# The second expert's low weight parts formed by VectorE, and a wait of each tile on its own expert

**Trace summary.** The page is one execution under the profiler, slowest core; times in us unless marked ns, Lnnn a source line. Parts: engine busy times, 40 slices in busy tenths (PEclk is TensorE's granted clock), DMA queues, the critical chain, the costliest instruction groups (busy, mean ns, idle before and its releaser), DMA issues.

```text
span 1537.4 us, 23921 instructions
## 1 busy us (share of the span) xinstructions
PE 1499.7 (98%) x7626; PEld 1264.3 (82%) x7627; DVE 471.5 (31%) x751; ACT 425.4 (28%) x715; POOL 205.0 (13%) x291
## 2 busy tenths in 40 slices
PE   8999889999899999999999999999999999999998
PEld 8788868888778888878888888888888888888887
DVE  4777712224354242324412112122121121211211
ACT  5554412224344243323321121211212112112121
POOL 3323350110000110321101001010010110100000
PEclk9999799999999999999999999999999999999999
DMA  5663651114263241123310010000100001001000
GB/s 111 164 178 83 213 158 42 49 43 139 71 231 113 85 156 46 52 85 112 92 35 14 7 38 18 28 15 14 35 14 35 14 14 35 14 8 37 5 28 15
DMA packets 97194, 101.74 MB, mean 66 GB/s; under 512 B 41048, under 2 KB 65112, under 8 KB 97120
## 3 DMA queue, kind: packets, MB, share of 16 engines
q1 hardware_dynamic: 85872, 71.60, 15.5%
q0 software_dynamic: 5920, 19.40, 4.4%
q10 hardware_dynamic: 5328, 9.70, 1.7%
HBM read 71.32 MB, written 29.36 MB: 65 GB/s over the span
## 4 chain that ended last, share of the span: by engine, by line
PE 91%; POOL 2%; DVE 2%; issue 2%; ACT 2%; DMA 1%; ACTq 0%; DVEq 0%; POOLq 0%; SPq 0%
PE banks L921 85%; PE banks L1139 2%; PE banks L1128 1%; PE banks L1201 1%; POOL w_lo L591 1%; POOL prob L575 1%; PE banks L983 1%; PE banks L968 0%; ACT prob L782 0%; PE banks L1042 0%; PE banks L1021 0%; ACT xrow L742 0%; DMA orow<-ys,cur_idx 0%; DVE junk L1295 0%; ACT w_hi L830 0%
## 5 line engine op out<-in xcount | busy, mean ns | idle before, releaser
L921 PE MATMUL banks<-xt_hi,gv_hi 128*128 128x512 f32 (+1 forms) x864 | 329.3, 381 | 0.1
L921 PE MATMUL banks<-xt_hi,gv_lo 128*128 128x512 f32 (+1 forms) x864 | 326.4, 378 | 0.0
L921 PE MATMUL banks<-xt_lo,gv_hi 128*128 128x512 f32 (+1 forms) x864 | 326.2, 378 | 0.0
L1555 DVE TENSOR_TENSOR hm<-hm,banks 128x512 f32<-128x512 f32 (+1 forms) x108 | 71.1, 659 | 554.6 <-PE banks L921 554.1
L921 PEld LDWEIGHTS banks<-xt_hi,gv_lo 128*128 128x128 f32 x864 | 162.5, 188 | 30.5
L921 PEld LDWEIGHTS banks<-xt_hi,gv_hi 128*128 128x128 f32 x864 | 162.6, 188 | 30.0 <-issue 0.5
L921 PEld LDWEIGHTS banks<-xt_lo,gv_hi 128*128 128x128 f32 x864 | 162.7, 188 | 29.5
L900 ACT ACTIVATE hm<-banks 128x512 f32<-128x512 f32 (+1 forms) x108 | 62.0, 574 | 361.4 <-PE banks L921 355.1
L921 PE MATMUL banks<-o_hi,ht_hi 128*128 128x512 f32 x408 | 159.1, 390 | 0.9 <-DVE ht_lo L1557 0.8
L921 PE MATMUL banks<-o_lo,ht_hi 128*128 128x512 f32 x408 | 158.9, 389 | 0.0
L921 PE MATMUL banks<-o_hi,ht_lo 128*128 128x512 f32 x408 | 158.8, 389 | 0.0
(11 more groups left out here) (201 smaller groups left out, 1838.4 us busy)
## 6 DMA issues: line engine op xcount, KB each, us to landing
raw_a<-in_moe_w SPq DMA_DIRECT2D x48, 256.0 KB, 4.5
raw_b<-in_moe_w SPq DMA_DIRECT2D x48, 256.0 KB, 5.5
ys<-yrow ACTq DMA_DIRECT2D x37, 256.0 KB
x_in<-in_x SPq DMA_DIRECT2D x32, 256.0 KB, 4.5
w_raw<-in_moe_w SPq DMA_DIRECT2D x32, 256.0 KB, 4.2
x<-xrow SPq DMA_DIRECT2D x32, 256.0 KB, 4.2
out<-orow SPq DMA_DIRECT2D x32, 256.0 KB, 2.3
raw_gv<-in_moe_w_gate SPq DMA_DIRECT2D x10, 256.0 KB
```

The lines of the kernel that those rows point to most:

```text
L921: return pe.matmul(o, lhs, rhs, start=start, stop=stop)
L1555: dve.tensor_tensor(hm[:, 0:n * P], hm[:, 0:n * P], bank[1][:, 0:n * P], ALU.mult).then_inc(hmul, 1)
```

**Timings so far.**

| what | us |
|---|---|
| time, median of 3 | 1538.74 |
| span of the profiled execution | 1537.4 |
| TensorE (PE) busy | 1499.7 (98%) |
| VectorE (DVE) busy | 471.5 (31%) |
| ScalarE (ACT) busy | 425.4 (28%) |
| GpSimd (POOL) busy | 205.0 (13%) |

**Computes.**

```python
logits = xn @ en.T / tau
expert_idx = np.argmax(logits, axis=1)
...
for e in range(E):
    mask = expert_idx == e
    ...
    h = np.maximum(x[mask] @ w1[e], 0.0)
    out[mask] = gate_w[mask, None] * (h @ w2[e])
```

**Patch.** GpSimd no longer writes the low parts of expert 1; VectorE writes four of them in the turn of tile 0, after the low part of tile 1's rows, and four in the turn of tile 1, after that of tile 2's rows. They count on w_low in place of w_pool. A new row of the table of tiles holds each tile's expert, and TensorE waits for 8 parts per earlier expert and those of its own that it needs; tile 1 has no wait on w_pool. The other counts are shifted to suit.

```diff
-                    sp.wait_ge(w_low, e * HC + (c + 1 - 2 * HC))
+                    sp.wait_ge(w_low, e * HC + (c + 1 - HC))
...
-            for c in range(2):
-                expert1_low(c)
-
             for k in range(4):
                 q = slice(QT[k], QT[k + 1])
                 pool.wait_ge(rt, RT_POS + (2 * k + 1))
...
             for t in range(4):
                 gather(t, t)
-            for c in range(2, HC):
-                expert1_low(c)
...
-                between = pe.value_load(tile_tab[0:1, 0, bass.ds(t, 1)], min_val=0, max_val=E - 2)
+                expert = pe.value_load(tile_tab[0:1, 4, bass.ds(t, 1)], min_val=0, max_val=E - 1)
...
                     if not first:
-                        pe.wait_ge(w_low, between * HC + (2 * q + 2))
-                    if fixed(t, 1):
-                        pe.wait_ge(w_pool, 2 * q + 2)
+                        pe.wait_ge(w_low, expert * HC + (2 * q + 2))
...
             did(dve.tensor_tensor(te["new"][:, 1:MT], te["f"][:, 1:MT], te["f"][:, 0:MT - 1], ALU.subtract))
+            did(dve.tensor_copy(tile_tab[:, 4, 0:MT], te["f"][:, 0:MT]), False)
...
+            def expert1_low(c):
+
+                dve.wait_ge(w1_high, c + 1)
+                dve.tensor_tensor(w_lo[:, 1, c, :, :].rearrange("p a f -> p (a f)"),
+                                  w_raw[:, 1, c, :, :].rearrange("p a f -> p (a f)"),
+                                  w_hi[:, 1, c, :, :].rearrange("p a f -> p (a f)").bitcast(F32),
+                                  ALU.subtract).then_inc(w_low, 1)
...
                 x_low(t + 1, r + 1)
-                if not (first or fixed(t, 1)):
+                if first or fixed(t, 1):
+                    for c in range(HC // 2 * t, HC // 2 * (t + 1)):
+                        expert1_low(c)
+                else:
                     half_split(dve, todo, low_part, 1)
```

More of the change, by code:

```diff
@@ L52, in build @@
     QT = (0, 9, 18, 26, NT)
-    RT_OH, RT_POS, RT_ROW, RT_TABS, RT_SHIFT, RT_DONE = 5, 20, 31, 39, 44, 47
+    RT_OH, RT_POS, RT_ROW, RT_TABS, RT_SHIFT, RT_DONE = 5, 20, 31, 40, 45, 48
     assert (B, NI, KD, NP, NG, NT) == (8, 4, 4, 4, 2, 34) and F1 == CW and F2 == 12 * P and E == 8
@@ L94, in build @@
         row_of = keep.new("row_of", [P, MT + 1], I32)
-        tile_tab = keep.new("tile_tab", [1, 4, 48], I32)
+        tile_tab = keep.new("tile_tab", [1, 5, 48], I32)
         cur_idx = keep.new("cur_idx", [P, 8], I32)
@@ L467, in _ @@
                 for c in range(HC):
-                    sp.wait_ge(w_low, e * HC + (c + 1 - 2 * HC))
+                    sp.wait_ge(w_low, e * HC + (c + 1 - HC))
                     load_chunk(e, c, raw(c), raw_s[c])
-            n = HC * (E - 2)
+            n = HC * (E - 1)
             for j in range(2):
@@ L640, in _ @@
                     gather(t, t % 4)
-            pool.wait_ge(w_low, HC * (E - 1))
+            pool.wait_ge(w_low, HC * E)
             for j in range(2):
@@ L1227, in group @@
                         if j < 2:
-                            pe.wait_ge(w_pool, HC + 4)
+                            pe.wait_ge(w_pool, 4)
                         else:
```

**Effect.** New time over old: 0.9946, so faster.

The kernel after the change took 1530.41 us (median of 5 runs, 1529.31 to 1532.03), the kernel before 1539.26 us (median of 5, 1538.68 to 1539.85): a ratio of 0.9946 with a 95% interval of 0.9934 to 0.9958, so 8.9 us or 0.54% faster. The profiled execution of the kernel after had a time of 1532.03 us and a span of 1530.0 us; that of before had a span of 1537.4 us.

A forecast was written before the change was run, and what follows sets the result against it. The prediction took TensorE to be fed by VectorE's short operations, then GpSimd, where routing ends and experts begin. Terms 4.2 + 4.4 + 4.3 = 12.9 us, less 1 us, gave 1527.0 us, range 1524.5 to 1531.5.

The forecast's parts named there:

- Step 1: Routing: without GpSimd's first two subtractions, two VectorE 128x8 operations take 0.18 us each and the routing ends 4.2 us earlier.
- Step 2: Routing after the first oh_a wait: wait shrinks to 1.0 us, clock stays 1.00, about 8.0 us replace 12.4; 4.4 us more.
- the first two terms: Routing: 4.2 us from ending the GpSimd-VectorE blocking and 4.4 us from the clock staying full.
- Step 3: Tile 1: its 2.60 us wait for GpSimd's subtractions and the low clock over nine matmuls both go; 4.3 us.
- The cost: Tiles 0 and 1: eight VectorE subtractions of 1.22 us each cost nothing, or 1 us if the margin is wrong.
- The 1 us taken off: Start of tile 0: 1 us deducted from the 12.9 us sum, since TensorE may idle before the first gathered rows land.
- the second term: Routing after the first oh_a wait: the clock stays at 1.00 instead of 0.50; 4.4 us, the least certain term.

**Why the prediction was right, and which of its terms was not.**

The kernel became faster, by 8.9 us (1539.26 to 1530.41 us, ratio 0.9946, 0.9934 to 0.9958). The prediction said 1527.0 us, with a range of 1524.5 to 1531.5; the measured time lies in it, near its slow end, since one of the three terms was nearly absent. The other two alone gave about 1530.2 us. The range covered that case with little to spare: in a second set of nine runs the changed kernel took 1531.83 us, just outside it.

**The main cause.** Of two stops of TensorE around the start of the experts, one shrank from 5.19 to 0.95 us and the other went away; they brought 4.45 us up to the start of tile 0 and 4.48 in tile 1. In the routing, two of GpSimd's subtractions for the low weight parts (4.75 us) had held up two short VectorE operations on the path to the first tile, 2.23 and 2.37 us in place of 0.17 each. And in tile 1 TensorE had waited 2.60 us, with a low clock behind it, for low parts of an expert whose weights that tile doesn't use. With the two subtractions put back alone, tile 0 started 4.20 us later and the time was 1536.44 us. With those two alone taken away in the kernel before, tile 1 still waited (2.97 us) and the time was 1535.61 us.

**Step 1, the blocking: right.** 4.2 us were forecast. TensorE's first product with oh_a, the table that GpSimd makes and the rows' numbers are made from, started 4.32 us earlier. Putting the two subtractions back on GpSimd shows that GpSimd's work is the cause, whichever VectorE operation with both inputs in SBUF happens to meet it: a scan of 0.17 us took 2.25, a product of 0.44 us took 2.15.

**Step 2, the clock in the routing: wrong.** It was said that the wait before that first product would shrink to 1.0 us and that the clock would then stay at 1.00, which would bring 4.4 us more. The wait was 0.95 us, as forecast, but the forecast looked at this wait alone. At full speed TensorE finished its first group and its warming before GpSimd's second part was there, so there was a second wait of 0.83 us, and the clock fell to 0.50 from about 173.3 us to the end of the routing. The forecast's evidence was a wait of 1.5 us at tile 0 that had left the clock at 1.00; it stood alone, while these two stood 3 us apart. Of the 4.4 us there remained 0.9 at the end of the routing, and 0.1 at the start of tile 0. More warming calls in both waits kept the clock at 1.00 and brought the end of the routing 3.4 us forward: 8.6 us in all against the kernel before, as the first two terms together had said. So the size of the term was right for the routing, its condition was not met, and, as told below, the time would not have followed.

**Step 3, tile 1: right.** 4.3 us were forecast and 4.48 came. With all eight subtractions on GpSimd but outside the routing, and the wait on the own expert only, the kernel took 1531.77 us beside 1531.83 for the changed kernel run beside it: this gain belongs to the wait, not to VectorE.

**The cost: right, with more room than forecast.** Eight subtractions, 9.2 us in all where 9.8 were forecast, on VectorE delayed nothing. The first half of hid_lo, the low part of the hidden values, ended 1.6 us before TensorE wanted it, where 1.0 was forecast.

**The 1 us taken off, and what was not forecast.** From the sum of the terms the forecast took off 1 us, because TensorE might idle before the first gathered rows land. In the first profiled execution of the changed kernel it did not, as its warming, slowed by the low clock, lasted until then; in the second, where the clock came back sooner, it idled 0.22 us. But in the kernel with more warming calls, which kept the clock up, it idled 3.64 us, and then ran tile 0 at 0.66 of full clock, so that what the second term brought was given back at once: that kernel took 1532.54 us. A part of this idling came from a gather that began 2.73 us after its index was copied in place of 0.96, for a cause that stays open. And a loss came from a place that the change does not touch: in the last tile of the experts the clock fell behind an old wait of 2.07 us, 1.6 us in the first profiled execution of the changed kernel; none in the second one. With warming calls in that wait the kernel took 1529.66 us and its profile had no fall, but as the fall can stay away without them, this doesn't show what they bring.

By terms: 4.45 us at the start of tile 0, 4.48 in tile 1, less 1.6 in the last tile, make 7.3 of the 7.4 us between the two spans. The 8.9 us is the difference of the medians; the profiled execution of the changed kernel was its slowest of five.

**What to carry to other kernels.**

A short VectorE operation that takes many times what its neighbours do, while GpSimd computes, is worth a look: move the GpSimd work out of the chain of short operations before counting on faster engines. Let a consumer wait for the parts it reads and no others, which costs a table entry. And credit a shortened wait with a higher clock only after following TensorE through the waits behind it, since at a higher clock it reaches the next producer sooner and idles there.

**What the runs showed of the hardware.**

- The granted clock fell to half after two waits of 0.95 and 0.83 us, 3 us apart, and stayed at 1.00 when both were filled with matmuls whose result nobody reads; a single wait of 1.5 us left it at 1.00, a wait of 3.64 us with one of 1.50 us close behind it brought it down. At the two levels the matmuls of 512 columns start every 0.23 and 0.43 us; these are 2.4 and 1.2 GHz.
- The same wait (2.07 and 2.08 us) in the same kernel was followed by a fall in one execution and by none in another, 1.6 us of difference, and the fall in the routing came at 173.3 and at 173.8 us, the return to full clock at 186.9 and at 184.0, and tile 0 started 1.2 us apart. The Trainium skill, TensorE: Matmul & The Clock Gate, section "What's actually happening", says that the monitor of the clock is not tied to the kernel's start, so that the place of a transition varies from run to run; these two executions agree with it.
- A VectorE operation with both inputs in SBUF that started while GpSimd subtracted ended with GpSimd's instruction (a scan of 0.17 us took 2.25) or 0.3 us after it (a product of 0.44 us took 2.15), and the profile shows this as VectorE's own busy time, not as a wait. Operations with one input in the banks kept their 0.44 to 0.69 us beside the same work.
- GpSimd's first gather began 0.96 us after its index was copied in the kernel before and the kernel after, and 2.73 us after it in the run with the clock held up, where the index was copied 3.4 us earlier; the trace names nothing that it waited for. In that run the DMA engines were still nearly full, up to about 181 us, when the index was copied at 178.9; in the kernel after they were idle by then. Whether that held the gather is not shown, and the cause is open.
